# Scalar engine evicts both turned keys before it rounds gates; step 0 packs on two queues with its updates in the MLP's PSUM; the last remainders come in another order

### Which function is being tuned?

```python
def _attn_ref(r, k, v, w, u):                      # (4, 8, 768, 48), fp32
    state = zeros((B, H, D, D))
    for t in range(S):
        cur = einsum('bhd,bhe->bhde', u[None] * kt, vt)
        y[:, :, t] = einsum('bhd,bhde->bhe', rt, state + cur)
        state = wt[:, :, :, None] * state + einsum('bhd,bhe->bhde', kt, vt)
    return y

x = attn_out.transpose(0, 2, 1, 3).reshape(3072, 384)
h = x @ moe_w_in                                   # 384 -> 2048
g = h * clip(h + 3.0, 0.0, 6.0) / 6.0
x = g @ moe_w_out                                  # 2048 -> 384
a, b = x @ moe2_w_a, x @ moe2_w_b                  # 384 -> 1536 each
out = (a * b) @ moe2_w_out                         # 1536 -> 384
```

### What does the change do?

In the mixed steps ScalarE evicts the turned keys of both groups, and then rounds the gate; before, the gate stood between the two evictions. In step 0 the updates are written to the banks of the MLP's sums and of its first hidden bank (which are first filled with zeros by VectorE), not to the bank of the outputs, so that `own_chunks` follows them in place 6 without waiting for the sums; ScalarE's eviction of y into X is split by heads there, and the two packing DMAs go out on the queues of SyncE and ScalarE, without waiting for the rest of y. VectorE computes the second half of the first bonus. In the last tile the products with the rounded part come before all products with the remainder, and VectorE evicts the middle of the three sums.

```diff
                     yield s, i, n if n >= 0 else None
             yield NSTEP, 0, NMIX - 1
+        def updates_at(s, x, g):
+            if s:
+                return att_ps[x][:, g]
+            return h_last[:] if x and g else acc_ps[:, 2 * x + g]
         def y_places(x):
...
                 sp.dma_start(slice_raw(n), src).then_inc(s_slice[n], 16)
             def pack(s):
-                sp.wait_ge(s_yeven, 3 * (s + 1))
+                sp.wait_ge(s_yeven, 3 * (s + 1) if s else 1)
                 sp.wait_ge(s_yodd, 6 * s + 2)
-                for half in range(2):
+                for half in range(2 if s else 1):
                     dst = X[64 * half + 48:64 * half + 64, :, s * SEG:(s + 1) * SEG]
                     sp.dma_start(dst, Y3[64 * half:64 * half + 48, :]).then_inc(s_pack, 16)
...
             for t in range(NB2):
                 for k in range(KT):
-                    sp.wait_ge(s_ev, KT * (NB1 + t) + k + 1)
+                    if t < NB2 - 1:
+                        sp.wait_ge(s_ev, KT * (NB1 + t) + k + 1)
+                    elif k == 1:
+                        sp.wait_ge(s_middle, 1)
+                    else:
+                        sp.wait_ge(s_ev, KT * (NB1 + t) + k // 2 + 1)
                     sp.dma_start(out_d[:, k, t * TB:(t + 1) * TB], X[:, k, t * TB:(t + 1) * TB]).then_inc(s_out, 16)
             sp.wait_ge(s_out, 16 * KT * NB2)
...
             def updates(s, x):
                 v_at, k_at = place_of(s, x) + 2 * S, decay_at(x)
                 pe.wait_ge(s_taken[x], NTAKEN * s + UPDATE)
+                if s == 0:
+                    pe.wait_ge(s_clear, 4)
                 pe.wait_ge(s_v[(2 * s + x) % 4], 16 * uses(s))
                 for c in range(NT):
                     for g in range(2):
                         for h in range(2):
                             at = c * P + HP * h
-                            last = nc.tensor.matmul(att_ps[x][head(h), g, c * D:(c + 1) * D],
+                            last = nc.tensor.matmul(updates_at(s, x, g)[head(h), c * D:(c + 1) * D],
                                                     cols(half(g), k_at + at, D), cols(half(g), v_at + at, D),
                                                     start=True, stop=True)
...
             def own_chunks(s, x):
                 v_at = place_of(s, x) + 2 * S
-                pe.wait_ge(s_sum[x], sums_before(s + 1))
+                if s:
+                    pe.wait_ge(s_sum[x], sums_before(s + 1))
                 for c in range(NT):
                     for g in range(2):
...
                 t, f, w, second = block_of(n), tile_of(n), width_of(n), n >= N1
                 nf = NF2 if second else NF1
                 pe.wait_ge(s_ghi, n + 1)
-                pe.wait_ge(s_glo, n + 1)
                 at = (2 if second else 1) * DM
-                for k in range(KT):
-                    if f == 0 and t:
+                order = [(k, p) for k in range(KT) for p in range(len(PASSES))]
+                if n == NALL - 1:
+                    order.sort(key=lambda kp: (PASSES[kp[1]][1], kp))
+                else:
+                    pe.wait_ge(s_glo, n + 1)
+                for k, p in order:
+                    wp, gp = PASSES[p]
+                    if f == 0 and t and p == 0:
                         pe.wait_ge(s_ev, KT * (t - 1) + k + 1)
-                    for p, (wp, gp) in enumerate(PASSES):
-                        last = nc.tensor.matmul(acc_ps[:, k, 0:w], weights(second, f, wp, at + k * P),
-                                                G[buffer(n)][:, gp, 0:w], start=(f == 0 and p == 0),
-                                                stop=(f == nf - 1 and p == 2))
-                    if n == NALL - 1:
+                    if n == NALL - 1 and gp:
+                        pe.wait_ge(s_glo, n + 1)
+                    done = p == (1 if n == NALL - 1 else 2)
+                    last = nc.tensor.matmul(acc_ps[:, k, 0:w], weights(second, f, wp, at + k * P),
+                                            G[buffer(n)][:, gp, 0:w], start=(f == 0 and p == 0),
+                                            stop=(f == nf - 1 and done))
+                    if n == NALL - 1 and done:
                         last.then_inc(s_last, 1)
                 if n < NALL - 1:
...
                     elif i == 6:
                         for x in range(2):
                             updates(s, x)
-                    else:
+                    if i == (7 if s else 6):
                         for x in range(2):
                             own_chunks(s, x)
...
                     for a in range(2):
                         m = a * NCS + n
                         new = carry[x][:, a, :] if n == NCS else cols(slice(0, P), k_at + m * D, D)
-                        u = att_ps[x][:, (m - 1) % 2, (m - 1) // 2 * D:((m - 1) // 2 + 1) * D]
+                        u = updates_at(s, x, (m - 1) % 2)[:, (m - 1) // 2 * D:((m - 1) // 2 + 1) * D]
                         if n == 1 and s % 2 == 0:
                             nc.vector.tensor_copy(new, u).then_inc(s_sum[x], 1)
...
             for x in range(2):
                 nc.vector.memset(A[x][:], 0.0).then_inc(s_clear, 1)
+            nc.vector.memset(acc_ps[:, :, 0:NT * D], 0.0).then_inc(s_clear, 1)
+            nc.vector.memset(h_last[:, 0:NT * D], 0.0).then_inc(s_clear, 1)
+            dve.wait_ge(s_u, 16)
             for x in range(2):
+                r_at, k_at, e_at = place_of(0, x), decay_at(x), EVEN_R + x
                 dve.wait_ge(s_rk[x], 32)
-                nc.vector.tensor_copy(AP(rkwd, decay_at(x), [[WID, P], [2, S // 2]]),
-                                      AP(rkwd, place_of(0, x) + S, [[WID, P], [2, S // 2]])).then_inc(s_bonus[x], 1)
+                nc.vector.tensor_copy(AP(rkwd, k_at, [[WID, P], [2, S // 2]]),
+                                      AP(rkwd, r_at + S, [[WID, P], [2, S // 2]])).then_inc(s_bonus[x], 1)
+                nc.vector.tensor_scalar(AP(rkwd, e_at + SEG, [[WID, P], [k_at + 1 - e_at, 2], [2, SEG // 2]]),
+                                        AP(rkwd, r_at + SEG, [[WID, P], [S + 1, 2], [2, SEG // 2]]),
+                                        u_sb[:, 2 * x + 1:2 * x + 2], None, ALU.mult).then_inc(s_bonus[x], 1)
             dve.wait_ge(s_clear, 2)
             dve.wait_ge(s_first, 16)
...
                 for t in range(4, NB1 + NB2):
                     if lo_after(t) == n:
                         split_lo(t)
+            dve.wait_ge(s_last, 2)
+            nc.vector.tensor_copy(X[:, 1, TOK - TB:TOK], acc_ps[:, 1, 0:TB]).then_inc(s_middle, 1)
         @block.scalar
         def _(act):
             def bonus(s, x):
                 r_at, k_at, e_at = place_of(s, x), decay_at(x), EVEN_R + x
                 act.wait_ge(s_rk[(2 * s + x) % 4], 32 * uses(s))
                 if s:
                     act.wait_ge(s_sum[x], sums_before(s))
-                for a in range(2):
+                for a in range(2 if s else 1):
                     j, at = 2 * x + a, a * SEG
                     dst = AP(rkwd, e_at + at, [[WID, P], [k_at + 1 - e_at, 2], [2, SEG // 2]])
...
                 for to, pairs in y_places(x):
                     if to is Y3 and s:
                         act.wait_ge(s_pack, 32 * s)
-                    nc.scalar.activation(y_out(to, s, x, slice(0, P), 0), y_in(x, slice(0, P), 0, pairs),
-                                         ACT.Copy).then_inc(s_yeven, 1)
+                    for rows in (slice(0, P),) if s or to is Y3 else (head(0), head(1)):
+                        last = nc.scalar.activation(y_out(to, s, x, rows, 0), y_in(x, rows, 0, pairs), ACT.Copy)
+                    last.then_inc(s_yeven, 1)
             def fill_hi(n):
...
                 at, w = STARTS[t], BLOCKS[t]
                 if t < NB1 + NB2 - 1:
                     act.wait_ge(s_o, first_of(t + 1))
-                for k in range(KT):
+                for k in (0, 2) if t == NB1 + NB2 - 1 else range(KT):
                     if t == NB1 + NB2 - 1:
                         act.wait_ge(s_last, k + 1)
...
                 if n is not None:
                     hidden_read(n)
                 if i == TOP:
-                    take_turned(s, 0)
+                    for x in range(2):
+                        take_turned(s, x)
                     if n is not None:
                         gate_hi(n)
-                    take_turned(s, 1)
                 elif i == 7:
                     if s and s + 1 < NSTEP:
                         bonus(s + 1, 1)
-                    for x in range(2):
-                        take_y(s, x)
+                    take_y(s, 0)
+                    if s == 0:
+                        act.wait_ge(s_yeven, 1)
+                        act.wait_ge(s_yodd, 2)
+                        act.dma_start(X[112:128, :, 0:SEG], Y3[64:112, :]).then_inc(s_pack, 16)
+                    take_y(s, 1)
                     if s == 0:
                         bonus(1, 1)
```

(1 more changed line is left out.)

### Where does the old version spend its time?

The page is one execution under the profiler, slowest core; times in us unless marked ns, Lnnn a source line. Parts: engine busy times, 40 slices in busy tenths (PEclk is TensorE's granted clock), DMA queues, the critical chain, the costliest instruction groups (busy, mean ns, idle before and its releaser), DMA issues.

```text
span 1007.3 us, 24608 instructions
## 1 busy us (share of the span) xinstructions
PE 977.8 (97%) x10904; PEld 842.1 (84%) x10904; DVE 452.1 (45%) x795; ACT 358.9 (36%) x658; POOL 141.2 (14%) x213
## 2 busy tenths in 40 slices
PE   5799999999999999999999999999999999999998
PEld 4688898887878788889999888888888888888886
DVE  6778786876767643333435222222232222222221
ACT  1554634444353444333446422221222221221212
POOL 2459322020202002000006510000000000000000
PEclk9899999999999999999999999999999999999999
DMA  5572231322221010000013200000000000000000
GB/s 199 163 240 84 66 103 57 96 87 66 71 65 40 4 53 1 1 1 1 1 48 119 70 0 1 32 1 1 32 1 1 32 0 1 32 1 1 32 1 31
DMA packets 17544, 46.16 MB, mean 46 GB/s; under 512 B 2336, under 2 KB 3360, under 8 KB 17440
## 3 DMA queue, kind: packets, MB, share of 16 engines
q1 hardware_dynamic: 17152, 44.21, 13.4%
q10 hardware_dynamic: 288, 0.40, 0.1%
HBM read 38.70 MB, written 4.72 MB: 43 GB/s over the span
## 4 chain that ended last, share of the span: by engine, by line
PE 87%; DVE 5%; ACT 3%; issue 2%; DMA 1%; POOL 1%; SPq 0%; ACTq 0%; DVEq 0%; POOLq 0%
PE h_ps L483 47%; PE acc_ps L499 32%; PE att_ps L400 3%; DVE rkwd L573 2%; DVE A L559 2%; PE att_ps L434 1%; ACT G L776 1%; PE att_ps L410 1%; PE att_ps L450 1%; PE att_ps L385 1%; POOL rkwd L350 1%; PE att_ps L422 1%; ACT A L699 1%; DMA rkwd<-rkw_in 0%; ACT A L708 0%
## 5 line engine op out<-in xcount | busy, mean ns | idle before, releaser
L483 PE MATMUL h_ps<-XH,W_rest 128*128 128x512 f32 x720 | 231.4, 389 | 0.0
L499 PE MATMUL acc_ps<-G,W 128*128 128x384 f32 (+1 forms) x1008 | 217.6, 360 | 0.0
L483 PE MATMUL h_ps<-XH,W 128*128 128x384 f32 (+1 forms) x672 | 208.3, 369 | 0.0
L499 PEld LDWEIGHTS acc_ps<-G,W 128*128 128x128 f32 x1008 | 181.0, 188 | 17.3
L622 DVE TENSOR_TENSOR G<-act,G 128x512 fp32r<-128x512 f32 (+1 forms) x184 | 124.6, 677 | 157.0 <-ACT G L776 156.9
L776 ACT ACTIVATE G<-act 128x512 fp32r<-128x512 f32 (+1 forms) x184 | 109.4, 595 | 197.2 <-PE acc_ps L499 100.1
L617 DVE TENSOR_TENSOR act<-act,h_ps 128x512 f32<-128x512 f32 x72 | 49.5, 688 | 282.2 <-ACT act L765 282.2
L483 PEld LDWEIGHTS h_ps<-XH,W_rest 128*128 128x128 f32 x720 | 135.1, 188 | 28.1
L765 ACT ACTIVATE act<-h_ps 128x512 f32<-128x512 f32 x72 | 43.1, 598 | 278.0 <-PE h_ps L483 278.0
L483 PE MATMUL h_ps<-X_lo,W_rest 128*128 128x512 f32 x360 | 140.0, 389 | 0.0
L483 PEld LDWEIGHTS h_ps<-XH,W 128*128 128x128 f32 x672 | 124.6, 189 | 14.0
(11 more groups left out here) (51 smaller groups left out, 655.7 us busy)
## 6 DMA issues: line engine op xcount, KB each, us to landing
rkwd<-rkw_in SPq DMA_DIRECT2D x47, 384.0 KB, 3.2
rkwd<-v_in SPq DMA_DIRECT2D x16, 384.0 KB, 2.9
W_raw<-w_in SPq DMA_DIRECT2D x16, 384.0 KB, 4.8
W_rest_raw<-w_in SPq DMA_DIRECT2D x10, 576.0 KB, 3.7
out<-X SPq DMA_DIRECT2D x18, 256.0 KB, 2.2
X<-Y SPq DMA_DIRECT2D x16, 72.0 KB, 2.7
W_first_raw<-w_in SPq DMA_DIRECT2D x2, 576.0 KB, 4.2
rkwd<-rkw_in ACTq DMA_DIRECT2D x1, 384.0 KB, 4.9
```

The lines of the kernel that those rows point to most:

```text
L483: last = nc.tensor.matmul(h_ps[i][:, 0:w], weights(second, f, wp, half * DM + k * P), X_lo[:, k, STARTS[t]:STARTS[t] + w] if xp else XH[:, ...
L499: last = nc.tensor.matmul(acc_ps[:, k, 0:w], weights(second, f, wp, at + k * P), G[buffer(n)][:, gp, 0:w], start=(f == 0 and p == 0), stop ...
```

### How long did it take before?

| | |
|---|---|
| median of 3 runs | 1010.49 us (1010.38 to 1012.16) |
| profiled execution | 1009.18 us |
| its span | 1007.3 us |
| TensorE matmuls busy | 977.8 us (97%) |
| VectorE busy | 452.1 us (45%) |
| ScalarE busy | 358.9 us (36%) |
| GpSimd busy | 141.2 us (14%) |
| TensorE busy from 0 to 48 us | 29.20 of 48.00 us |
| TensorE busy from 48 to 352 us | 297.26 of 304.00 us (eight windows summed) |
| granted clock | 0.997 |

### Did it help?

Run time went down by 0.66%.

The changed kernel takes 1004.3 us (median of four runs, 1003.37 to 1005.71) against 1010.43 us before: a ratio of 0.9934, 95% interval 0.9919 to 0.9949. Its profiled execution took 1004.03 us with a span of 1002.2 us; the profiled execution of before took 1009.18 us, 1.25 us less than its median, so the two spans differ by 5.1 us where the medians differ by 6.1 us.

What follows compares the result with a forecast made beforehand. TensorE was taken to bound the kernel after the first 48 us, busy 97% of the span. The terms 3.0 + 2.0 + 0.4 + 0.7 = 6.1 us led from 1010.5 to 1004.4 us, range 1002.3 to 1007.0.

Steps and rivals of the forecast that it cites:

- The turned keys: Steps 1 to 7: second-group updates no longer wait for ScalarE's eviction of turned keys behind the gates; 3.0 us gained.
- Step 0: Second group's own-chunk products run under the sums and packing starts earlier, on two queues; 2.0 us gained.
- the shared bonus: Step 0: the first bonus pair, 1.19 us, is shared between two engines; 0.4 us gained.
- The end: Last products: six of nine skip VectorE's remainder, three evictions become two beside one of VectorE; 0.7 us gained.
- The feared slower end: Late second bonus in step 0, fills delaying first scores, 3.4 us returning as key waits: some 1013 us; slower 0.02.

### Why was the prediction right in its sum and wrong in its parts?

The main cause of the measured gain is one exchange in ScalarE's order: in the seven mixed steps it evicts both groups of turned keys before it rounds the gate, so that TensorE's updates of the second group no longer wait behind a gate which itself waits for TensorE's projection. With this exchange alone the kernel took 1005.86 us, 0.9939 of the time before (0.9921 to 0.9957); with everything else of the change and without it, 1010.65 us, 0.9992 (0.9979 to 1.0005). In the traces the stretch that holds the seven exchanges lasted 937.9 and 937.8 us without it, 932.6 and 933.0 us with it: 4.9 us less in the kernel before, 5.2 us less in the changed one, or 0.70 to 0.74 us a step.

The forecast of 1004.4 us met the 1004.3 us measured because an error on one side made up for one on the other: the mechanism of its largest term was right, the sum was luck.

- *The turned keys, put at 3.0 us.* Right in mechanism, and right that the gates come no later (in a step in the middle the gate starts 0.1 us behind the end of TensorE's projection before and after), but too small: 4.9 to 5.2 us by the traces. The term was read from a wait of 3.4 us in six places, seen only up to 330 us; a seventh brought it to 4.0 us. The rest is how idle time of TensorE is recorded: it counts from the modelled end of a matmul, here some 0.2 us behind its start, while matmuls without a break start on each other's heels. From the first update to the next hidden tile it was 1.97 us before and 1.23 us after, 0.74 us less, with a wait of 0.53 us in the row.
- *Step 0, put at 2.0 us, and 0.4 us for the shared bonus.* This step of the prediction failed. The parts worked: the first scores started 0.6 us earlier (6.81 against 7.43 us), 0.5 us of it by the shared bonus, and the second group's last products followed the sums at once. But TensorE then stopped for 2.85 us, by all signs until its next block of instructions had come, and afterwards waited 1.4 us instead of 1.0 us for ScalarE's second bonus, so that the first hidden tile started at 48.16 us, 0.66 us later than before. At the scores of place 4 in step 1, behind all that step 0 can win or lose, the changed kernel stood at 61.95 us and the one before at 61.78 us. The prediction counted on TensorE going through all the small products at the end of step 0 without a break, and did not ask whether its instructions would be there.
- *Why taking the pause away was not enough.* With two weight slices loaded later, the packet of instructions started 0.9 us earlier, the pause fell to 1.02 us and the first hidden tile started 1.4 us earlier. Yet the halved clock, which follows TensorE's idle time, then lasted through the second hidden tile (3.05 us from its start to that of the next work instead of 1.67 us), the lead was gone by 58.62 us, and the kernel took 1003.78 us. That the clock took the lead is read from the rows; no run held the clock.
- *The end, put at 0.7 us.* This step failed too. The evictions did end 0.76 us earlier after the last remainder, but the span ended 7.61 us after the last gate's product, against 7.64 us before. Three stores of 256 KB, 0.79 MB in all, keep the DMA engines at about 400 GB/s for 2 us in both; what counts by these rows is when the first of them starts, and the new order, which finishes all three sums at the end, made the first eviction 0.14 us later.
- *The feared slower end* (a late second bonus because ScalarE waits for odd rows, two new fills of PSUM, more waits for the keys that VectorE multiplies by decays) came in one part and for another reason. ScalarE's last eviction of y in step 0, split by heads, takes 0.98 us instead of 0.49 us and stands ahead of the second bonus; the wait of TensorE's next scores for that bonus grew from 1.0 to 1.4 us. The prediction took that wait at its old 1.0 us and put no cost on the split. The rest did not come: the fills were done at 3.74 us, ahead of the first work on loaded data at 6.07 us, and TensorE's waits for those keys up to 330 us were 7.4 us after and 7.7 us before.

Open: the medians differ by 6.1 us and the traced pair by 5.1 us. Up to 1 us may be owed to the rest of the change, or to the first 60 us, where the traces themselves differ by 2.6 us between kernels with the same step 0; the interval of the run without the exchange, from 2.1 us faster to 0.5 us slower, does not decide it. That the pause ends with the block of instructions is inferred from the packets' times in four traces and from one run that moved the loads; that just these loads held the packet up is likely, not shown by itself. What keeping that eviction of y whole would give back in step 0 was not run.

### What carries over to other kernels?

Where an in-order engine serves the bottleneck engine and also does work that waits for it, put first what the bottleneck waits for: one exchange of two calls gave all of the gain that the runs can tell from none. Price such a wait from start to start of the work around it, not by the idle time in the row. A faster stretch must be followed up to the next point where it meets the rest: here an instruction block, a slower eviction, a lower clock and a full store queue took back what had been won. And splitting an instruction has its price even off the busiest engine, if that engine waits behind it.

### What did the runs show of the hardware?

- TensorE's instruction blocks can come late (inferred from the packets' times). In a row of small products without waits it paused 0.65 to 2.85 us at the same place of the program in four traces, and went on 2.3 to 2.7 us after the start of an instruction packet; in the trace after that packet started when a burst of data loads (369 to 396 GB/s) ended.
- A short idle time can cost more than itself. In the trace after, the granted clock fell while TensorE paused (no matmul from 37 to 39 us) and was 0.50 until about 52 us. A hidden tile of nine products took 1.67 us there at the full level, from its start to that of the next work, and 3.05 us at the halved one in the run with the slices later.
- The idle time of TensorE before small matmuls, 0.53 us in the row, stood for 0.74 us of time won.
- Two ScalarE evictions of 48x384 took 0.98 us, one of 128x384 took 0.49 us: with fewer partitions in each, the split doubled the time.
